# Moving streamed buffers to multiples of 64 bytes and reordering the start of a convolution and two-MLP kernel

**Profile.** The page is one execution under the profiler, slowest core; times in us unless marked ns, Lnnn a source line. Parts: engine busy times, 40 slices in busy tenths (PEclk is TensorE's granted clock), DMA queues, the critical chain, the costliest instruction groups (busy, mean ns, idle before and its releaser), DMA issues.

```text
span 1167.2 us, 25915 instructions
## 1 busy us (share of the span) xinstructions
PE 1153.9 (99%) x9618; PEld 952.8 (82%) x9618; DVE 836.5 (72%) x1194; ACT 714.3 (61%) x1265; POOL 455.7 (39%) x457
## 2 busy tenths in 40 slices
PE   8899999999999999999999999999999999999998
PEld 6678899788888888888888888888888888888888
DVE  6787777678776777777777777787767777766643
ACT  6776665655666656665566665566656566655554
POOL 4876732707136080440806317072360804500000
PEclk9999999999999999999999999999999999999999
DMA  6311000000000000000000000000000000000001
GB/s 154 95 33 28 15 15 12 5 15 15 15 15 5 12 15 15 15 13 3 15 15 15 15 9 8 15 15 15 14 3 14 15 15 2 10 6 1 15 5 25
DMA packets 104996, 21.48 MB, mean 18 GB/s; under 512 B 98496, under 2 KB 103616, under 8 KB 104896
## 3 DMA queue, kind: packets, MB, share of 16 engines
q1 hardware_dynamic: 104752, 19.95, 8.9%
q10 hardware_dynamic: 144, 0.03, 0.0%
HBM read 13.66 MB, written 6.29 MB: 17 GB/s over the span
## 4 chain that ended last, share of the span: by engine, by line
PE 93%; DVE 3%; POOL 2%; ACT 1%; issue 1%; DVEq 0%; POOLq 0%; ACTq 0%
PE acc_all L924 5%; PE acc_all L933 4%; PE acc_all L929 4%; PE h_all L844 4%; PE acc_all L949 4%; PE acc_all L959 4%; PE acc_all L951 4%; PE acc_all L953 4%; PE acc_all L957 4%; PE acc_all L908 4%; PE acc_all L921 4%; PE h_all L864 4%; PE h_all L862 4%; PE h_all L854 4%; PE h_all L887 4%; PE h_all L884 4%
## 5 line engine op out<-in xcount | busy, mean ns | idle before, releaser
L1328 ACT ACTIVATE g_hi<-h_all 128x512 fp32r<-128x512 f32 x256 | 153.3, 599 | 231.5 <-PE h_all L887 212.4
L1543 DVE TENSOR_TENSOR g_lo<-gate,g_hi 128x512 fp32r<-128x512 f32 x232 | 204.2, 880 | 116.6 <-ACT g_hi L1305 114.0
L1548 DVE TENSOR_TENSOR g_lo<-h_all,g_hi 128x512 fp32r<-128x512 f32 x256 | 176.7, 690 | 111.4 <-ACT h_all L1331 110.1
L1305 ACT ACTIVATE g_hi<-gate 128x512 fp32r<-128x512 f32 x232 | 146.3, 630 | 137.9 <-DVE gate L1537 136.3
L1530 DVE TENSOR_SCALAR clip<-h_all 128x512 f32<-128x512 f32 x255 | 174.8, 685 | 46.8 <-PE h_all L885 46.2
L596 POOL TENSOR_TENSOR y_part<-y_part,raw 64x512 f32<-64x512 f32 x14 | 18.1, 1292 | 456.8 <-ACT raw L1354 425.8
L1286 ACT ACTIVATE clip<-clip,half 128x512 f32<-128x512 f32 x255 | 182.0, 714 | 8.1 <-DVE clip L1530 7.4
L1537 DVE TENSOR_TENSOR gate<-h_all,clip 128x512 f32<-128x512 f32 x232 | 160.5, 692 | 10.8 <-ACT clip L1286 5.4
L1331 ACT ACTIVATE h_all<-h_all 128x512 f32<-128x512 f32 x256 | 152.5, 596 | 0.0
L924 PE MATMUL acc_all<-g_lo,w_down 64*128 64x512 f32 x232 | 92.4, 398 | 0.7 <-DVE g_lo L1543 0.6
L926 PE MATMUL acc_all<-g_lo,w_down 64*128 64x512 f32 x232 | 92.4, 398 | 0.0
(11 more groups left out here) (439 smaller groups left out, 5021.1 us busy)
## 6 DMA issues: line engine op xcount, KB each, us to landing
out_y<-raw SPq DMA_DIRECT2D x180, 32.0 KB, 1.5
x_blocks<-in_x SPq DMA_DIRECT2D x120, 32.0 KB, 1.9
raw<-in_moe_w_out SPq DMA_DIRECT2D x6, 384.0 KB, 3.5
raw<-in_moe_w_in SPq DMA_DIRECT2D x8, 256.0 KB, 5.2
rest_blocks<-in_x SPq DMA_DIRECT2D x60, 32.0 KB, 2.0
raw<-in_moe_w_in SPq DMA_DIRECT2D x3, 512.0 KB, 3.3
stage<-in_moe_w_out SPq DMA_DIRECT2D x2, 384.0 KB, 7.4
raw<-in_moe_w_in SPq DMA_DIRECT2D x4, 128.0 KB, 5.8
```

The source lines that it names most:

```text
L1305: nc.scalar.activation(g1_hi[step.s % G_RING][:, :], gate1_of(step)[:, :], ACT.Copy).then_inc(g1_hi_ready, 1)
L1328: nc.scalar.activation(gate2_hi(step)[:, :], src, ACT.Gelu_apprx_sigmoid).then_inc(g2_hi_ready, 1)
L1543: nc.vector.tensor_tensor(g1_lo[k][:, :], gate1_of(step)[:, :], g1_hi[k][:, :].bitcast(FP32), ALU.subtract).then_inc(g1_lo_ready, 1)
L1548: nc.vector.tensor_tensor(gate2_lo(step)[:, :], bank2(step)[:, :], gate2_hi(step)[:, :].bitcast(FP32), ALU.subtract).then_inc(g2_lo_ready, 1)
```

**Old kernel.**

- time, median of three (lowest to highest): 1166.85 us (1166.77 to 1167.08)
- profiled execution: time, span: 1168.96 us, 1167.2 us
- mean granted clock of PE: 0.999 of full
- PE busy: 1153.9 us (99%), 9618 matmuls
- DVE, ACT, POOL busy: 72%, 61%, 39%
- chain that ended last: PE 93%, DVE 3%, POOL 2%, ACT 1%, issue 1%
- PE busy from 10 to 15 us, 30 to 35 us, 50 to 60 us: 2.73, 3.17, 7.12 us
- granted clock from 10 to 15 us, 15 to 20 us, after 20 us: 0.93, 0.73, 1.00

**Computes.**

```python
w = exp(weight - max(weight)); w = w / (sum(w) + 1e-09)      # per head, 7 taps
x = conv(x, w)                                               # out[s] = sum_k w[k] * x[s - 6 + k], zeros before s = 0
h = x.reshape(8192, 192) @ moe_w_in                          # 192 -> 2048
g = where(h >= 1, h, where(h <= -1, 0, (h + 1) ** 2 / 4))
x = g @ moe_w_out                                            # 2048 -> 192
h = x @ moe2_w_in
g = h * (1 / (1 + exp(-1.702 * h)))
out = g @ moe2_w_out
```

**Modification.**

- `spare` shrinks from 110 to 104 floats. The streamed buffers behind it begin 32 bytes lower, from 32 past a multiple of 64 bytes to a multiple of 64.
- The first x is loaded with two neighbouring tokens per partition instead of one, and its transposes write every second column, batch 0 in one PSUM bank and batch 1 in another; DVE's first product is made per batch.
- PE runs one warm-up matmul of 512 columns two steps before the first convolution's sum is complete, and two of 256 columns when it is.
- SP issues weight chunks 4 and 5 ahead of the second tile's x. DVE turns the rest of that x in slot 3 instead of 4.
- POOL's weight splits of 1024 columns go in 2 pieces in the first MLP and 4 in the second (before: 1, and 2 in the last chunks), and POOL waits for the second tile's x before it splits chunk 8.
- ACT rounds the rest of x one slot behind the main part and keeps the halo one slot later; its weight splits and products move by a slot or two.
- Around the first tile's end PE does downs 13 and 14 in slot 15, up 16 alone in slot 16, up 17 and down 15 in slot 17, ups 18 and 19 and down 16 in slot 18.

```diff
+    AHEAD_FROM = F_TILES + SOLO_LAG
-        spare = sb("spare", [P, 110])
+        spare = sb("spare", [P, 104])
-        xt_main = acc2[0]
-        xt_by_batch = xt_main.rearrange("p (b t) -> p b t", b=BATCH)
+        xt_by_batch = acc_all[:, 2 * TT:4 * TT].rearrange("p (b t) -> p b t", b=BATCH)[:, :, 0:SPAN]
+        FIRST_SUMS = BATCH + TAPS - 1
-        PREP_FIRST = dict(turn={2: [0], 3: [1], 4: [2]}, hi={13: [0, 1]}, lo={14: [0, 1]})
-        PREP_SECOND = dict(turn={2: [0], 3: [1], 4: [2]}, hi={13: [0], 14: [1]}, lo={14: [0], 15: [1]})
-        PREP = dict(turn={2: [0, 1], 3: [2]}, hi={10: [0], 11: [1]}, lo={12: [0], 13: [1]})
+        PREP_FIRST = dict(turn={2: [0], 3: [1, 2]}, hi={13: [0], 14: [1], 15: [2]}, lo={14: [0], 15: [1]})
+        PREP_SECOND = dict(turn={2: [0], 3: [1], 4: [2]}, hi={13: [0], 14: [1], 15: [2]}, lo={14: [0], 15: [1]})
+        PREP = dict(turn={2: [0, 1], 3: [2]}, hi={10: [0], 11: [1], 12: [2]}, lo={12: [0], 13: [1]})
 load_first
-                    sp.dma_start(x_first[:, 2 * b:2 * b + 2, :], x[b, 0:SPAN, :].rearrange("(q p) d -> p q d", p=P)
+                    sp.dma_start(x_first[:, 2 * b:2 * b + 2, :], x[b, 0:SPAN, :].rearrange("(p q) d -> p q d", p=P)
 the order of loads
-            for n in range(2, 4):
+            for n in range(2, 6):
                 load_raw(n)
             load(1)
-            for n in range(4, 10):
+            for n in range(6, 10):
                 load_raw(n)
 POOL
-                    pieces = 2 if n > 2 * N_CHUNKS - 5 else 1
+                    pieces = 4 if n >= N_CHUNKS else 2
             convolve_second([4, 5, 6, 7])
+            pool.wait_ge(x_from_dve, 4)
             split_weights(8)
 PE
+                def every_second(bank, q):
+                    return bank.rearrange("p (t q) -> p q t", q=2)[:, q, :]
-                    for j in (2 * b, 2 * b + 1):
-                        ins = nc.tensor.transpose(xt_main[:, j * P:(j + 1) * P], x_first[:, j, 0:DM], ident[:, :])
-                ins.then_inc(xt_main_ready, 1)
+                    for q in range(2):
+                        ins = nc.tensor.transpose(every_second(acc2[b][:, 0:SPAN], q), x_first[:, 2 * b + q, 0:DM],
+                                                  ident[:, :])
+                    ins.then_inc(xt_main_ready, 1)
-                if FIRST_UPS - 1 <= n < BEHIND - 1:
+                if F_TILES <= n <= AHEAD_FROM:
+                    up1(one)
+                if FIRST_UPS - 1 <= n < F_TILES - 1 or AHEAD_FROM <= n < BEHIND - 1:
                     up1(back(tile, side, s, -1))
-                if n >= SOLO_LAG:
+                if n == F_TILES - 1:
+                    down1(back(tile, side, s, SOLO_LAG))
+                    down1(back(tile, side, s, 1))
+                elif n >= SOLO_LAG and n != F_TILES:
                     down1(back(tile, side, s, SOLO_LAG))
             convolve_rest()
+            pe.wait_ge(conv_sum, FIRST_SUMS - 2)
+            warm_up(h[1])
+            pe.wait_ge(conv_sum, FIRST_SUMS)
+            warm_up(h[1], HALF_TT)
+            warm_up(h[1], HALF_TT)
 ACT
-            SPLIT_SLOTS = {1: [(3, None)], 3: [(4, 0), (4, 1)], 4: [(5, 0), (5, 1)], 6: [(6, 0), (6, 1)],
-                           8: [(7, 0), (7, 1)], 12: [(8, 0)], 14: [(8, 1)], 15: [(9, 0)], 16: [(9, 1)],
+            SPLIT_SLOTS = {1: [(3, None)], 2: [(4, 0), (4, 1)], 3: [(5, 0), (5, 1)], 6: [(6, 0), (6, 1)],
+                           8: [(7, 0), (7, 1)], 12: [(8, 0)], 15: [(8, 1)], 16: [(9, 0)], 18: [(9, 1)],
-            PRODUCT_SLOTS = {5: [0, 1], 7: [2, 3], 9: [4], 10: [5], 11: [6]}
+            PRODUCT_SLOTS = {4: [0], 5: [1], 7: [2, 3], 9: [4], 10: [5], 11: [6]}
 DVE
-            dve.wait_ge(xt_main_ready, 1)
-            nc.vector.tensor_scalar(x_sum[:, :, :], xt_by_batch, own_tap(own_e, OWN_MAIN, 0), None, ALU.mult
-                                    ).then_inc(conv_sum, 1)
-            nc.vector.reduce_sum(own_sum[:, :], own_e[:, :, :], AXIS.X).then_inc(own_sum_ready, 1)
+            for b in range(BATCH):
+                dve.wait_ge(xt_main_ready, b + 1)
+                nc.vector.tensor_scalar(x_sum[:, b, :], xt_by_batch[:, b, :], own_tap(own_e, OWN_MAIN, 0), None, ALU.mult
+                                        ).then_inc(conv_sum, 1)
+                if b == 0:
+                    nc.vector.reduce_sum(own_sum[:, :], own_e[:, :, :], AXIS.X).then_inc(own_sum_ready, 1)
```

More of the change, by code:

```diff
@@ L1179, in transpose_raw @@
             def transpose_raw():
+                def every_second(bank, q):
+                    return bank.rearrange("p (t q) -> p q t", q=2)[:, q, :]
                 for b in range(BATCH):
                     pe.wait_ge(first_x_loaded[b], 16)
-                    for j in (2 * b, 2 * b + 1):
-                        ins = nc.tensor.transpose(xt_main[:, j * P:(j + 1) * P], x_first[:, j, 0:DM], ident[:, :])
-                ins.then_inc(xt_main_ready, 1)
+                    for q in range(2):
+                        ins = nc.tensor.transpose(every_second(acc2[b][:, 0:SPAN], q), x_first[:, 2 * b + q, 0:DM],
+                                                  ident[:, :])
+                    ins.then_inc(xt_main_ready, 1)
                 for q in range(2):
-                    cols = slice(q * P, (q + 1) * P)
-                    nc.tensor.transpose(xt_rest[:, cols], x_first[:, 2 + q, D - P:D], ident[:, :])
-                    ins = nc.tensor.transpose(xt_rest[0:DR, cols], x_first[:, q, DM:D], ident[:, :])
+                    nc.tensor.transpose(every_second(xt_rest, q), x_first[:, 2 + q, D - P:D], ident[:, :])
+                    ins = nc.tensor.transpose(every_second(xt_rest[0:DR, :], q), x_first[:, q, DM:D], ident[:, :])
                 ins.then_inc(xt_rest_ready, 1)
@@ L1379, in round_x @@
                     nc.scalar.activation(hi[:, :], x_sum_flat, ACT.Copy).then_inc(x_from_act, 1)
-                else:
+                elif part == 1:
                     unpack_x(tile)
@@ L1383, in round_x @@
                     nc.scalar.activation(rest[DR:P, :], x_sum_rest[DR:P, :], ACT.Copy).then_inc(x_from_act, 1)
+                else:
                     nc.scalar.activation(x_raw[:, :, 0:HALO], x_raw[:, :, SPAN:SPAN + HALO], ACT.Copy).then_inc(halo_kept, 1)
@@ L1492, in _ @@
                                  scale=own_inv[DR:P, OWN_REST:OWN_REST + 1]).then_inc(x_from_act, 1)
-            act.wait_ge(conv_sum, TAPS)
+            act.wait_ge(conv_sum, FIRST_SUMS)
             nc.scalar.activation(x_hi[:, :], x_sum_flat, ACT.Copy, scale=own_inv[:, OWN_MAIN:OWN_MAIN + 1]
@@ L1699, in _ @@
                     nc.vector.reciprocal(own_inv[:, :], own_sum[:, :]).then_inc(own_inv_ready, 1)
-                dve.wait_ge(conv_sum, k)
+                dve.wait_ge(conv_sum, BATCH + k - 1)
                 nc.vector.scalar_tensor_tensor(x_sum[:, :, k:SPAN], xt_by_batch[:, :, 0:SPAN - k],
```

**Predicted.** The tensor engine, 93% of the chain that ends last, was taken as the bound. Terms mainly in the first 60 us summed to -4.1, with later waits about -4.8 us: 1162.0 us predicted, between 1155.0 and 1165.3.

**Effect.** New time over old: 0.9759, so faster.

| | before | after |
|---|---|---|
| time, median (lowest to highest) | 1166.96 us (1166.77 to 1168.48), 4 runs | 1139.27 us (1138.40 to 1139.64), 4 runs |
| span of the profiled execution | 1167.2 us | 1137.4 us |
| from slot 1's clip to slot 24's | 61.0 us | 57.4 us |
| one tile (16 slots) of the paired stage | 71.05 us | 69.40 us |
| paired stage, slot 25's clip to slot 255's | 1022.4 us | 998.6 us |

The ratio is 0.9759 with an interval from 0.9742 to 0.9776: the changed kernel is 27.7 us faster. "Clips" are the starts of DVE's clip, one to a slot (slot 0 has two), read from the trace; the distance of two pairs is that of the starts of their matmuls.

A forecast was written before the change was run, and what follows sets the result against it.

The forecast's parts named there:

- the alignment: Streamed buffers: if their 32-byte offset caused 0.233 instead of 0.213 us spacing, 88 us saved, to about 1074; chance 15%.
- the collision at x_rest_b: Second tile's x: holding GpSimd and two down steps ahead leave at most 0.2 of a 2.0 us wait: -1.8 us.
- the wait for rest_lo: GpSimd's two weight splits start earlier because x is turned a slot earlier; of the 1.8 us wait: -1.5 us.
- w_down: The 0.7 us wait hangs on the same GpSimd chain, which moves less than the tensor engine: +0.6 us.
- the warm-ups: First eight matmuls: filling an idle stretch avoids the low clock, 1.5 us, less GpSimd's pacing: -1.0 us.
- the first x: At the start: longer x rows and the split first product: -0.4 us.
- some more for waits later: Waits after 57 us: some more gain, taking the sum from -4.1 to about -4.8 us.

The follow-up runs named there:

- Trains of matmuls: A separate kernel of nothing but trains of 24 matmuls, operands at different offsets; 512 float32r columns: 226.7 to 228.1 ns at 0/0, 233.4 and 233.3 at 32/0.

**Why the time fell by 27.7 us and the forecast of 4.8 us was wrong.**

**The main cause.** A matmul of 512 float32r columns started 0.2333 us after the one before while the streamed operand lay 32 bytes off its weights modulo 64 bytes, and 0.2267 us once both started at multiples of 64. The kernel before with this alone (a spare buffer of 104 instead of 110 floats) took 1144.78 us, ratio 0.9793; the changed kernel without it 1163.54 us, ratio 0.9938. What counts is the offset between the two operands, not where either starts: with 32 bytes ahead of the weights too, both off together, the time was 1139.27 us. The forecast of 1162.0 us is near the 1163.54 us of the changed kernel without the alignment, and partly by luck, since its terms did not come out one by one.

**The sum that it makes.** 232 paired slots of 19 pairs at 6.67 ns each are 29.4 us. The slot did fall by that, from 4.433 to 4.306 us. Measured from DVE's clip of slot 25 to that of slot 255 the paired stage gained 23.7 us, since the faster pace brought a new wait of 0.28 us once a tile: DVE's subtraction g_lo stood behind another, y_rest, that took 1.52 us beside GpSimd. With y_rest moved back the stage took 994.2 instead of 998.6 us and the whole 1134.35 us, and with the alignment alone it took 998.9, so that the wait came with the pace and not with the other parts.

**The step that failed.** The forecast left the alignment out of its sum, at nothing; it named it as a rival with 15% and, if it should act, 88 us. Measured, it was 24.3 us (1163.54 less 1139.27). For the 88 us the forecast took a spacing of 0.213 us (half of that at the low clock) for what an aligned buffer would give, and asked whether the gap of 0.020 us was all alignment or none of it. It was a third: 0.0067 us. The rest stays with aligned operands; bfloat16 comes closer, at 0.2158.

**The argument that misled.** The forecast dismissed the alignment because the last stage, which streams the weight buffers, showed no better spacing while these buffers lay at multiples of 64. But there the g buffers are the weights of the matmul, and these were 32 bytes off: the offset between the two operands was the same. Trains of matmuls showed it, with the weights alone off by 32 bytes at 232.9 ns and both off at 227.2. Besides, the matmuls of that stage that stream weights have 384 and 192 columns, and at 384 columns the trains showed no cost at all (173.3 ns at either offset). A counterexample with another shape and with the roles exchanged was none.

**The terms at the start.** PE is the tensor engine, DVE the vector engine, ACT the scalar engine; an up or a down is the group of matmuls into or out of 128 hidden columns. The terms were forecast at -1.8 us for the collision at x_rest_b, -1.5 for the wait for rest_lo, +0.6 for w_down, -1.0 for the warm-ups, -0.4 for the first x, with some more for waits later. All but the alignment together gained between 3.4 us (1163.54 against the 1166.96 of the table) and some 7 us (by the ratio of 0.9938 to the kernel before, measured beside it), and 5.7 us between two profiles: in direction right and in size near. The single terms were not:

- The collision: a subtraction of DVE for the second tile's x (x_rest_b) had taken 2.77 us beside a split of GpSimd, and PE had waited 2.0 us for it. Both are gone, but neither remedy did what was forecast. Without GpSimd's hold the subtraction still took 0.69 us, and the time from DVE's clip of slot 1 to that of slot 24 was 57.50 against 57.44 us; the split came later anyway, since it waited for ACT's rounding of that chunk. The downs ahead of the up hide something else: the change moved the subtraction a slot back, and in PE's old order PE waited 1.5 us for it, unstretched as it was, and that stretch grew by 1.7 us.
- The wait for rest_lo (GpSimd's weight split) was forecast to shrink by 1.5 us. It shrank by 1.1 at the old pace (1.8 to 0.7 us, with the alignment taken back) and by 1.7 at the new one (2.8 with the alignment alone, 1.1 with the whole change). With the old order of loads it was 3.0 us, and the granted clock fell to 0.50 during it, which cost 2.8 us more in that profile.
- The wait for w_down did not change by the new start: 0.7 us at the old pace, 1.1 at the new one, with and without it. The 0.6 us that were forecast did not come, and the 0.4 us by which it grew belong to the pace.
- A wait of 1.2 us for g_hi came that the sum did not have. It is a collision of the kind that was to be removed: DVE's y_rest took 1.35 us instead of 0.72 beside GpSimd, DVE's next instruction and ACT's g_hi came late by it, and PE waited for g_hi. It stood in every profile with the new start and in none with the old one (0.7 us at the old pace); which part of the change brought it was not tried.
- The warm-ups: the kernel before had its clock at 0.56 and 0.58 of full from 14 to 18 us in the profile, and the changed one at 1.00. But it was at 1.00 too without the warm-ups, and with the alignment alone, behind idle stretches of 2.1 and 2.3 us, where the kernel before had 2.3. Slot 1's clip came 1.7 us earlier than before (16.66 against 18.37 us), and with the alignment alone, on the old start, it came at 16.60. So no gain of the warm-ups, nor one of the longer rows, is shown.

**What stays open.** Why the offset costs what it does, and why equal offsets of 16 or 48 bytes are slower than equal offsets of 0 or 32, the runs don't tell. Nor do they tell why, with the inputs of the ups alone off by 32 bytes, the aligned downs came 0.2303 us apart instead of 0.2271. How often the clock falls at the start was not counted.

**What to carry to other kernels.**

Where the tensor engine is busy all the time, don't read its busy share: take the distance of two starts, and for float32r operands of 512 columns put the streamed operand and the weights at the same multiple of 32 bytes modulo 64, and measure. Such a cost of 3% on every matmul looks like a property of the engine until one buffer is moved. And when the bounding engine gets faster, look for the instruction of another engine that now comes last once a tile, since it can take back a part of the gain (here 4 of 29 us), and moving one subtraction gave it back.

**What the runs showed of the hardware that was not expected.**

The spacing of float32r matmuls of 512 columns went from 226.7 to 237.8 ns with nothing changed but the start addresses of the operands. At 384 and 256 columns and in bfloat16 (215.8 ns) the 32 bytes made no difference.

A vector instruction can be held off by a train of GpSimd's instructions until a gap comes. In the profile of the changed kernel without the hold one g_lo took 5.33 us instead of 0.69, while six GpSimd instructions, the first of them already under way, passed one behind the other, and PE stood still for 3.8 us behind it:

```profile
78.02 5.33 DVE L1558 TENSOR_TENSOR g_lo<-gate,g_hi 128x512 fp32r<-128x512 f32 x1 [0.70 <-ACT g_hi L1319]
...
79.29 1.04 POOL L676 TENSOR_TENSOR last_low<-x_raw,own_n 128x512 f32<-128x512 f32 x1
80.28 0.61 POOL L616 TENSOR_TENSOR x_sum_rest<-x_raw_rest,own_n 128x256 f32<-128x256 f32 x1
80.86 1.26 POOL L682 TENSOR_TENSOR x_sum<-x_sum,last_low 128x512 f32<-128x512 f32 x1
82.07 0.72 POOL L619 TENSOR_TENSOR x_sum_rest<-x_sum_rest 128x256 f32<-128x256 f32 x1
83.27 0.68 DVE L1545 TENSOR_SCALAR clip<-h_all 128x512 f32<-128x512 f32 x1
83.40 0.79 PE L925 MATMUL acc_all<-g_lo,w_down 64*128 64x512 f32 x1 [3.83 <-DVE g_lo L1558]
```

From 82 us on, still within PE's idle time, and up to about 89 us the granted clock was 0.50, the lower of its two levels (1.2 of 2.4 GHz). This execution took 1145.66 us, and the other three of the same kernel 1138.4 to 1139.0. The Trainium skill, page "SBUF — State Buffer", section "Terms", says that VectorE and GpSimd arbitrate for a shared port pair that one instruction holds to its end, while the other fully blocks; the stretched g_lo and y_rest agree with that (5.33 and 1.52 us against 0.69). That a vector instruction can lose several turns in a row is what this trace adds. The changed kernel with the old order of loads had the same wait of 3.8 us in its profile, beside the one of 3.0 us and the lower clock behind each, and that execution took 1149.45 us against 1140.7 to 1141.1 of its others. The other ten profiles of the whole kernel have no such g_lo.
